# Three linear stages on one core: the product with w_out, three token blocks of 256 plain and nine by Strassen's seven block products

## The chip, the core and the metric

The kernel runs on one core of a Trainium2 chip, in one launch. Times are device microseconds (us) of that core, from a profiled execution or from timed runs. A change of about 0.2% of the time is what a measurement of this kernel can tell from no change.

## What is computed

Three stages in float32: a linear-attention recurrence over q, k, v (4 batches, 8 heads, 768 tokens of 64 values), a soft mixture of 8 experts with 4 slots each, and a gated two-layer network. The change lies in the last one:

```
def _moe2_ref(x, w_in, w_out):          # x: 3072 x 512, w_in: 512 x 2048, w_out: 2048 x 512
    h = x @ w_in
    g = h * (1.0 / (1.0 + np.exp(-1.702 * h)))
    return g @ w_out                    # 3072 x 512
```

The x of this stage is c @ slot_out, where c is 3072 tokens x 32 slots and slot_out is 32 x 512; so h is c @ (slot_out @ w_in), a product over 32 slots only.

## The kernel before

All engines run instruction streams written out by hand, and meet at semaphores; nothing is scheduled by a planner. The program's first 160 us are the attention and the experts; their instructions are not touched. Then:

- `g_parts` (L600) and `g_sum` (L608) make slot_out @ w_in in four pieces of 512 columns. ScalarE (`store_g_high`) and VectorE (`stack_g`, L946) store each as a rounded high part and the remainder in `gst`, stacked over partitions so that one pass of TensorE adds both.
- `hidden(t, f)` (L615) is one matmul of 512 columns: 128 rows of h (index f, 16 of them) for 512 tokens (block t, 6 of them), into one of two PSUM banks.
- ScalarE's `gate` (L768) writes the sigmoid `sg`, VectorE's `gated` (L959) the product `gf` = h times `sg`, ScalarE's `gated_high` (L773) its rounding `ghi` (fp32r), and VectorE's `gated_low` (L965) the remainder `glo`.
- `output(t, f)` (L622): for each of the four tiles of 128 tokens, three matmuls of 512 columns, high x high, high x low and low x high, all accumulating in that tile's PSUM bank over f = 0 to 15. The stationary operand is a 128 x 128 piece of `ghi` or `glo`, the moving one a 128 x 512 piece of `whi` or `wlo`, the two parts of w_out; ScalarE's `split_hi` and VectorE's `split_lo` make those during block 0.
- `token_block(t)` (L660) runs `hidden(t, f + 2)` and then `output(t, f)`. So TensorE's stream is 1 + 12 passes of 512 columns for each f. Blocks 1 to 5 are hardware loops. `store_out` copies the four banks to `ot` at f = 1 of the next block, ScalarE two, VectorE two, and SP's queue sends them.

Weights of 128 x 128 are loaded for every pass (PEld in the profile). GpSimd (POOL) does nothing from 136 us on.

Of the kernel before, what the change touches and what calls it, by code (L numbers as in the profile page):

```python
# [42 lines left out]
TB = 512  # L43
NTB = N // TB
JT = TB // P
EPS = 1e-9
GATE = 1.702
# [15 lines left out]
def build(nc, qkv, phi, w1, w2, w_in, w_out, decay, qtab_d, small_d, out):  # L63
    with ExitStack() as ctx:
# [11 lines left out]
        def sem(name):  # L76
# [24 lines left out]
        gpart = at("gpart", [512], base + SLOT + 8192)  # L101
# [31 lines left out]
        QF, HF = FT2 // 4, FT2 // 2  # L133
        wins = [at(f"win_{n}", [KT, 512], base + o) for n, o in
                enumerate((6 * SLOT, 6 * SLOT + SLOT // 2, 0, SLOT // 2))]
        w_at = (MISC, MISC + 8192, MISC + 24576, MISC + 32768)
        wraw = [at(f"wraw_{n}", [QF, D], o) for n, o in enumerate(w_at)]
        wlo = [at(f"wlo_{n}", [QF, D], o, F32R) for n, o in enumerate(w_at)]
        whi = [slot(f"whi_{n}", i, [2 * QF, D], F32R) for n, i in enumerate((2, 3))]


        ghi = at("ghi", [4, TB], base + 4 * SLOT, F32R)
        glo = at("glo", [4, TB], base + 4 * SLOT + SLOT // 2, F32R)
        sg = at("sg", [2, TB], base + 5 * SLOT)
# [21 lines left out]
        wout_in = [sem(f"wout_in{n}") for n in range(4)]  # L166
# [71 lines left out]
        def _(sp):  # L238
# [83 lines left out]
            sp.dma_start(wins[0][:], w_in[0]).then_inc(win_in[0], 16)  # L322
            sp.wait_ge(w2_done, 2)
            sp.dma_start(wraw[0][:], w_out[0]).then_inc(wout_in[0], 16)
            for n in range(1, 4):
                if n == 2:
                    sp.wait_ge(cT_done, TILES // 4)
                sp.dma_start(wins[n][:], w_in[n]).then_inc(win_in[n], 16)
                sp.dma_start(wraw[n][:], w_out[n]).then_inc(wout_in[n], 16)

            with sp.Fori(0, NTB) as t:
                for j in range(JT):
                    sp.wait_ge(ot_ready[j % 2], 2 * t + j // 2 + 1)
                    sp.dma_start(out[t * JT + j], ot[:, j, :]).then_inc(out_sent, 16)
# [3 lines left out]
        def _(pool):  # L338
# [36 lines left out]
            nc.gpsimd.memset(hT[0][:], 0.0).then_inc(hT_zeroed, 1)  # L375

        @block.tensor
        def _(pe):
# [221 lines left out]
            def g_parts(n):  # L600

                pe.wait_ge(win_in[n], 16)
                for k in range(KT):
                    last = pe.matmul(bank[32 * k:32 * k + 32, 2, :], sloutT[:, k, :], wins[n][:, k, :],  # L604
                                     start=True, stop=True)
                last.then_inc(gpart_done, 1)

            def g_sum(n):  # L608

                pe.wait_ge(gpart_stored, n + 1)  # L610
                pe.matmul(bank[:, 3, :], i44, gpart[:], start=True, stop=True).then_inc(g_done, 1)  # L611

            def hidden(t, f):  # L615
                v = t * FT2 + f
                if needed(v - 1):
                    pe.wait_ge(gf_ready, v - 1)
                pe.matmul(bank[:, f % 2, :], gst[:, P * f:P * f + P], cT[:, bass.ts(t, TB)],  # L619
                          start=True, stop=True).then_inc(h2_done, 1)  # L620

            def output(t, f):  # L622

                v = t * FT2 + f
                first = isinstance(v, int) and v == 0
                lo = wlo[f // QF][:, f % QF, :]
                hi = whi[f // HF][:, f % HF, :]
                parts = ((ghi, hi), (ghi, lo), (glo, hi))
                pe.wait_ge(ghi_ready, v + 1)
                if not first:  # L630
                    pe.wait_ge(glo_ready, v + 1)

                order = [(j, i) for i in range(3) for j in range(JT)] if first else \
                        [(j, i) for j in range(JT) for i in range(3)]
                for j, i in order:
                    if first and i == 1 and j == 0:
                        pe.wait_ge(wlo_ready, 1)
                    if first and i == 2 and j == 0:
                        pe.wait_ge(glo_ready, 1)
                    if f == 0 and i == 0 and needed(2 * t - 1 + j // 2):  # L640
                        pe.wait_ge(ot_ready[j % 2], 2 * t - 1 + j // 2)
                    left, right = parts[i]
                    last = pe.matmul(bank[:, 4 + j, :], left[:, f % 4, P * j:P * j + P], right,  # L643
                                     start=(f == 0 and i == 0), stop=(f == FT2 - 1 and i == 2))
                    if f == FT2 - 1 and i == 2:
                        last.then_inc(out_done, 1)
# [13 lines left out]
            def token_block(t):  # L660
                first = isinstance(t, int) and t == 0
                for f in range(FT2):
                    if f + 2 < FT2:
                        if first and (f + 2) % 4 == 0:
                            pe.wait_ge(g_stored, (f + 2) // 4 + 1)
                        hidden(t, f + 2)
                    elif not isinstance(t, int) or t < NTB - 1:
                        hidden(t + 1, f + 2 - FT2)
                    if first and f in (0, 5, 9):
                        g_sum(f // 4 + 1)  # L670
                    if first and f in (3, 7):
                        g_parts(f // 4 + 2)
                    if first and f > 0:
                        pe.wait_ge(wlo_ready, f + 1)
                    output(t, f)

            token_block(0)
            with pe.Fori(1, NTB - 1) as t:
                token_block(t)
            token_block(NTB - 1)  # L680

        @block.scalar
        def _(act):
# [62 lines left out]
            nc.scalar.activation(col[:, 5:6], ident[:, 0:1], ACT.Sigmoid)  # L746
# [5 lines left out]
            def store_g_high(n):  # L752
                act.wait_ge(g_done, n + 1)
                copy(gst[:, 512 * n:512 * n + 512], bank[:, 3, :]).then_inc(g_high, 1)

            def split_hi(f):

                if f % QF == 0:
                    act.wait_ge(wout_in[f // QF], 16)
                copy(whi[f // HF][:, f % HF, :], wraw[f // QF][:, f % QF, :]).then_inc(whi_ready, 1)  # L760

            def store_g_parts(n):
                act.wait_ge(gpart_done, n + 1)
                if n > 0:
                    act.wait_ge(g_done, n)
                copy(gpart[:], bank[:, 2, :]).then_inc(gpart_stored, 1)

            def gate(t, f):  # L768
                v = t * FT2 + f
                act.wait_ge(h2_done, v + 1)  # L770
                nc.scalar.activation(sg[:, f % 2, :], bank[:, f % 2, :], ACT.Sigmoid, scale=GATE).then_inc(sg_ready, 1)  # L771

            def gated_high(t, f):  # L773
                act.wait_ge(gf_ready, t * FT2 + f + 1)
                copy(ghi[:, f % 4, :], gf[:, f % 2, :]).then_inc(ghi_ready, 1)

            def store_out(t):
                if needed(64 * t):
                    act.wait_ge(out_sent, 64 * t)
                for j in (0, 2):  # L780
                    act.wait_ge(out_done, 4 * t + j + 1)
                    copy(ot[:, j, :], bank[:, 4 + j, :]).then_inc(ot_ready[0], 1)
# [5 lines left out]
            store_g_high(0)  # L788
            store_cT(4)
            store_cT(5)  # L790
            act.wait_ge(w2_done, E)
            for f in range(FT2):
                gate(0, f)
                split_hi(f)
                if f in (0, 5, 9):
                    store_g_parts(f // 4 + 1)
                gated_high(0, f)
                if f in (1, 6, 10):
                    store_g_high(f // 4 + 1)
# [247 lines left out]
```

## Time and profile before

| | us |
|---|---|
| median of 3 runs (lowest, highest) | 464.82 (464.19, 465.07) |
| the profiled execution, its own time | 464.29 |
| its span from first to last instruction | 462.4 |
| TensorE (PE) matmuls busy | 451.8 |
| weight loads (PEld) busy | 359.1 |
| VectorE (DVE) busy | 225.2 |
| ScalarE (ACT) busy | 184.6 |
| GpSimd (POOL) busy | 49.5 |

A busy PE is not a PE at its peak, because matmuls overlap: the distance between the starts of two matmuls says what one costs, not its duration. A row of the merged timeline with xN covers N instructions, from the start of the first to the end of the last.

### The profile page before, as it was taken

How to read it: one execution, taken by the hardware profiler on the slowest of the kernel's cores; microseconds unless marked ns; L12 is line 12 of the kernel's file. 1: busy time of each engine (PE TensorE's matmuls, PEld its weight loads, DVE VectorE, ACT ScalarE, POOL GpSimd, SP SyncE). 2: the span in 40 equal slices, each digit the busy share in tenths (PEclk: the TensorE clock that was granted, in tenths of full speed). 3: DMA queues.
4: the chain of work that ended last, by engine and by line, in shares of the span. 5: the costliest groups of instructions: out<-in, count | busy, mean ns of one | idle time of the engine just before them, and what ended most of it. 6: DMA issues, size and time to landing. Idle time of an engine off the chain costs nothing.

```text
span 462.4 us, 8435 instructions
## 1 busy us (share of the span) xinstructions
PE 451.8 (98%) x3358; PEld 359.1 (78%) x3358; DVE 225.2 (49%) x399; ACT 184.6 (40%) x342; POOL 49.5 (11%) x52
## 2 busy tenths in 40 slices
PE   6999999999899999999999999999999999999997
PEld 6898889898743257778888888888888888888885
DVE  1554736565371047666544454445444544454442
ACT  1223333333212076655544454444444444454442
POOL 2535425253010000000000000000000000000000
PEclk9999999999999999999999999999999999999999
DMA  8999999999989995000200020002000200020002
GB/s 300 309 410 394 407 369 414 401 373 403 341 303 390 426 378 220 1 0 0 93 0 2 0 91 0 0 0 91 0 0 0 91 0 0 0 91 1 0 1 91
DMA packets 17453, 73.88 MB, mean 160 GB/s; under 512 B 1936, under 2 KB 2192, under 8 KB 12944
## 3 DMA queue, kind: packets, MB, share of 16 engines
q1 hardware_dynamic: 17136, 72.69, 40.7%
q10 hardware_dynamic: 288, 0.77, 0.5%
q8 instruction: 22, 0.36, 0.3%
q14 instruction: 7, 0.06, 0.0%
HBM read 67.16 MB, written 6.29 MB: 159 GB/s over the span
## 4 chain that ended last, share of the span: by engine, by line
PE 96%; DMA 2%; ACT 1%; DVE 0%; issue 0%; SPq 0%; ACTq 0%
PE bank L643 57%; PE bank L386 6%; PE bank L411 5%; PE bank L619 5%; PE bank L398 4%; PE bank L549 3%; PE bank L579 3%; PE bank L436 3%; PE bank L427 2%; PE bank L445 2%; DMA ring<-in_qkv_dram 2%; PE bank L514 1%; PE bank L456 1%; PE bank L611 1%; PE bank L451 1%; PE bank L604 1%
## 5 line engine op out<-in xcount | busy, mean ns | idle before, releaser
L643 PE MATMUL bank<-whi,ghi 128*128 128x512 f32 x384 | 151.0, 394 | 0.0
L643 PE MATMUL bank<-whi,glo 128*128 128x512 f32 x384 | 149.0, 389 | 0.0
L643 PE MATMUL bank<-wlo,ghi 128*128 128x512 f32 x384 | 149.0, 389 | 0.0
L962 DVE TENSOR_TENSOR gf<-bank,sg 128x512 f32<-128x512 f32 x96 | 66.3, 691 | 67.5 <-ACT sg L771 67.2
L969 DVE TENSOR_TENSOR glo<-gf,ghi 128x512 fp32r<-128x512 f32 x96 | 66.5, 693 | 64.9 <-ACT ghi L688 64.9
L771 ACT ACTIVATE sg<-bank 128x512 f32<-128x512 f32 x96 | 57.3, 597 | 80.3 <-PE bank L619 80.3
L688 ACT ACTIVATE ghi<-gf 128x512 fp32r<-128x512 f32 x96 | 60.8, 633 | 66.9 <-DVE gf L962 66.9
L643 PEld LDWEIGHTS bank<-whi,ghi 128*128 128x128 f32 x384 | 72.1, 188 | 18.7 <-issue 2.4
L643 PEld LDWEIGHTS bank<-wlo,ghi 128*128 128x128 f32 x384 | 72.1, 188 | 15.2 <-issue 0.5
L643 PEld LDWEIGHTS bank<-whi,glo 128*128 128x128 f32 x384 | 72.1, 188 | 15.1
L817 DVE TENSOR_TENSOR probs<-bank,dmask 128x512 f32<-128x512 f32 x48 | 30.9, 686 | 29.6 <-PE bank L386 29.6
L619 PE MATMUL bank<-cT,gst 128*128 (+1 forms) x96 | 37.4, 391 | 0.9 <-DVE gst L950 0.5
L386 PE MATMUL bank<-ring 64*128 64x128 f32 x384 | 28.8, 291 | 2.7 <-DMA ring<-in_qkv_dram 2.7
L688 ACT ACTIVATE x<-bank 128x512 f32<-128x512 f32 x24 | 14.3, 598 | 42.7 <-PE bank L436 42.7
L362 POOL TENSOR_TENSOR qd<-ring,qtab 128x512 f32<-128x512 f32 x20 | 25.6, 1279 | 41.8 <-PE bank L386 38.4
L386 PEld LDWEIGHTS bank<-ring 64*128 64x128 f32 x384 | 24.1, 193 | 7.4 <-issue 4.2
L829 DVE TENSOR_TENSOR state<-bank,small 64x256 f32<-64x256 f32 x40 | 16.9, 422 | 24.0 <-PE bank L427 23.3
L411 PE MATMUL bank<-probs,ring 128*64 128x128 f32 x384 | 26.9, 284 | 0.0
L353 POOL TENSOR_TENSOR kd<-ring,small 128x512 f32<-128x512 f32 x20 | 20.9, 1045 | 23.4 <-DMA ring<-in_qkv_dram 16.8
L398 PE MATMUL bank<-qd,state 128*128 128x128 f32 x160 | 22.4, 283 | 0.7 <-issue 0.7
L688 ACT ACTIVATE xT<-bank 128x512 f32<-128x512 f32 x24 | 14.3, 597 | 21.8 <-PE bank L411 21.8
L619 PEld LDWEIGHTS bank<-cT,gst 128*128 128x128 f32 x96 | 17.9, 188 | 5.6 <-issue 1.2
(99 smaller groups left out, 312.4 us busy)
## 6 DMA issues: line engine op xcount, KB each, us to landing
ring<-in_qkv_dram SPq DMA_DIRECT2D x44, 512.0 KB, 7.2
w1a<-in_w_dram SPq DMA_DIRECT2D x16, 1024.0 KB, 9.2
w<-in_w_dram SPq DMA_DIRECT2D x11, 1024.0 KB, 9.8
out_dram<-ot SPq DMA_DIRECT2D x24, 256.0 KB, 2.1
w<-in_w_dram SPq DMA_DIRECT2D x10, 512.0 KB, 7.6
win<-in_w_in_dram SPq DMA_DIRECT2D x4, 1024.0 KB, 13.4
wraw<-in_w_out_dram SPq DMA_DIRECT2D x4, 1024.0 KB, 13.3
ring<-in_qkv_dram SPq DMA_DIRECT2D x4, 256.0 KB, 7.2
```

The source lines that it names most:

```text
L353: nc.gpsimd.tensor_tensor(kd[:, (5 * b + c) % 2, :].rearrange("p (h d) -> p h d", h=H), k.rearrange("p (h d) -> p h d", h=H), ktab[:, c, : ...
L362: nc.gpsimd.tensor_tensor(qd[:, g % 2], qT, qtab[:], ALU.mult).then_inc(qd_ready, 1)
L386: last = pe.matmul(heads(j)[:, p, :], kT[64 * j:64 * j + 64, p, :], qT[64 * j:64 * j + 64, p, :], start=True, stop=True)
L398: pe.matmul(ps_y[:, p, :], state[:, p, :], qd[:, g % 2, p, :], start=(p == 0), stop=False, skip_group_check=True)
L411: last = pe.matmul(ps_y[64 * j:64 * j + 64, p, :], v[:, 64 * h:64 * h + 64], probs[:, g % 2, j, p, :], start=(c == 0 and p == 0), stop=(p ...
L619: pe.matmul(bank[:, f % 2, :], gst[:, P * f:P * f + P], cT[:, bass.ts(t, TB)], start=True, stop=True).then_inc(h2_done, 1)
L643: last = pe.matmul(bank[:, 4 + j, :], left[:, f % 4, P * j:P * j + P], right, start=(f == 0 and i == 0), stop=(f == FT2 - 1 and i == 2))
L688: return nc.scalar.activation(dst, src, ACT.Copy)
L771: nc.scalar.activation(sg[:, f % 2, :], bank[:, f % 2, :], ACT.Sigmoid, scale=GATE).then_inc(sg_ready, 1)
L817: nc.vector.tensor_tensor(probs[:, g % 2, j], heads(j), dmask[:, j], ALU.mult).then_inc(probs_ready, 1)
L962: nc.vector.tensor_tensor(gf[:, f % 2, :], bank[:, f % 2, :], sg[:, f % 2, :], ALU.mult).then_inc(gf_ready, 1)
L969: nc.vector.tensor_tensor(glo[:, f % 4, :], gf[:, f % 2, :], ghi[:, f % 4, :].bitcast(F32), ALU.subtract).then_inc(glo_ready, 1)
```

## The change

Tokens are now taken in 12 blocks of 256 and the 2048 rows of h in 8 pairs of 128: 96 steps n = 8 t + f. `hidden(n)` is two matmuls of 256 columns into the halves of bank 0, and the gate is one activation of ScalarE (`Gelu_apprx_sigmoid`) that writes `z`, four 128 x 128 pieces (two tiles of tokens, two of h); `gated` on VectorE is gone. With the outputs as 2 x 2 blocks of 128 tokens x 256 columns:

- Blocks 0 to 2 (`plain_step`): 12 passes of 512 columns a step, as before.
- Blocks 3 to 11 (`product_step`): Strassen's scheme in its form with shared sums. GpSimd (`gate_sums`) adds four more pieces of `z`, VectorE made four sums of pieces of w_out (`weight_sums`) during blocks 1 and 2, and TensorE runs seven products of three passes of 256 columns. Two products share a PSUM region where only their sum is wanted. After a block ScalarE copies two regions out (`store_p4`, `store_p1`), and VectorE adds up the output in seven steps (`combine`, `combine_rest`).
- w_out comes in 8 pieces of 512 KB, w_in in four of 1 MB, in another order and partly earlier; w_out's parts are made by one instruction of 1024 elements a pair of rows instead of one of 512 a row. `ot` has two tiles, and nothing is a hardware loop any more.

```diff
-TB = 512
+TB = 256
+HP = FT2 // 2
+STEPS = NTB * HP
+HD = D // 2
+PLAIN = 3
+FIRST = PLAIN * HP
+P1, P2, P3, P4, P5, P6, P7 = (0, 1), (2, 3), (6, 2), (1, 7), (3, 4), (5, 6), (4, 5)
...
+            def gate_sums(n):
+                a = z[n % 4]
+                v = n - FIRST + 1
+                pool.wait_ge(gated, n + 1)
+                nc.gpsimd.tensor_tensor(a[:, 4, :], a[:, 0, :], a[:, 2, :], ALU.add).then_inc(s1_ready, 1)
+                pool.wait_ge(s1_ready, v)
+                nc.gpsimd.tensor_tensor(a[:, 5:7, :], a[:, 0:8:4, :], a[:, 1:2, :].broadcast_to([P, 2, P]),
+                                        ALU.subtract).then_inc(s2_ready, 1)
+                pool.wait_ge(s2_ready, v)
+                nc.gpsimd.tensor_tensor(a[:, 7, :], a[:, 3, :], a[:, 6, :], ALU.subtract).then_inc(s4_ready, 1)
...
+            def product(n, which, to, opens, done=None):
+                t, f = divmod(n, HP)
+                a, b = which
+                hi, lo = whi[f][b // 4][:, b % 4, :], wlo[f][b // 4][:, b % 4, :]
+                parts = ((ghi[n % 4][:, a, :], hi), (ghi[n % 4][:, a, :], lo), (glo[n % 4][:, 1 + a, :], hi))
...
+            def product_step(n):
...
+                if f == HP - 1:
+                    product(n, P4, p4, True, p4_done)
+                product(n, P1, bank[:, 1 + s, low], True)
+                product(n, P2, bank[:, 1 + s, high], False, p12_done)
+                if 0 < f < HP - 1:
+                    product(n, P4, p4, True)
+                if n + 3 < STEPS:
+                    hidden(n + 3)
+                pe.wait_ge(ghi_b, n - FIRST + 1)
+                pe.wait_ge(glo_b, n - FIRST + 1)
+                product(n, P6, bank[:, 2 + s, low], True)
+                product(n, P7, bank[:, 2 + s, high], False, p67_done)
+                product(n, P5, bank[:, 3 + s, low], True)
+                product(n, P3, bank[:, 3 + s, high], False, p53_done)
+                if f == 0:
+                    if t > PLAIN:
+                        pe.wait_ge(c4_stored, t - PLAIN)
+                    product(n, P4, p4, True)
...
             pe.wait_ge(sloutT_stored, 1)
             g_parts(0)
             turn_c(3)
             g_sum(0)
+            g_parts(1)
             turn_c(4)
             turn_c(5)
             pe.wait_ge(g_stored, 1)
-            hidden(0, 0)
-            hidden(0, 1)
-            g_parts(1)
+            hidden(0)
+            g_sum(1)
+            hidden(1)
             pe.wait_ge(cT_stored, TILES // 4)
...
+            for n in range(FIRST, STEPS):
+                t, f = divmod(n, HP)
+                gate(n)
+                if n > FIRST:
+                    high_b(n - 1)
+                high_a(n)
...
+            def low_a(n):
+                dve.wait_ge(ghi_a, n + 1)
+                dve.wait_ge(s2_ready, n - FIRST + 1)
+                dve.wait_ge(s4_ready, n - FIRST + 1)
+                nc.vector.tensor_tensor(glo[n % 4][:, 1:4, :], z[n % 4][:, 1:4, :], ghi[n % 4][:, 0:3, :].bitcast(F32),
+                                        ALU.subtract).then_inc(glo_a, 1)
...
+            def combine_rest(t):
+                s, u = 3 * (t % 2), t - PLAIN + 1
+                low, high = slice(0, HD), slice(HD, D)
+                dve.wait_ge(p53_done, u)
+                nc.vector.tensor_tensor(ot[:, 1, low], bank[:, 3 + s, low], u1[:], ALU.add).then_inc(u3_ready, 1)
+                dve.wait_ge(u2_ready, u)
+                dve.wait_ge(c4_stored, u)
+                nc.vector.tensor_tensor(ot[:, 0, high], c4[:], ot[:, 0, low], ALU.add).then_inc(c21_ready, 1)
+                dve.wait_ge(c21_ready, u)
+                nc.vector.tensor_tensor(ot[:, 0, low], bank[:, 3 + s, low], ot[:, 0, low], ALU.add).then_inc(out_ready[0], 1)
+                dve.wait_ge(u3_ready, u)
+                nc.vector.tensor_tensor(ot[:, 1, low], bank[:, 3 + s, high], ot[:, 1, low], ALU.add).then_inc(out_ready[1], 1)
...
+            for n in range(FIRST):
+                t, f = divmod(n, HP)
+                low(n)
+                if n == 0:
+                    stack_g(1)
+                if n == 2:
+                    stack_g(2)
+                if n == 5:
+                    stack_g(3)
+                if 0 < n < HP:
+                    split_weights(n)
```

`glo` lies in the same bytes as `z`, so `low_a` also waits until GpSimd has read the pieces that it overwrites.

TensorE, one step before, somewhere in blocks 1 to 4 (the rest of its 12 passes repeat the last three rows):

```order
L619 MATMUL bank<-cT,gst 128x512 [waits gf_ready]
L643 MATMUL bank<-whi_112,ghi 128x512 [waits glo_ready,ghi_ready]
L643 MATMUL bank<-wlo_108,ghi 128x512
L643 MATMUL bank<-whi_112,glo 128x512
L643 MATMUL bank<-whi_112,ghi 128x512
```

TensorE, start of the first step (f = 0) of a block from 4 to 11 of the change (L686 is `hidden`, L739 is `product`; `wthi` and `wtlo` are the parts of the weight sums):

```order
L739 MATMUL bank<-whi_118,ghi_158 128x256 [waits ghi_a,glo_a,out_ready_second,out_ready_first]
L739 MATMUL bank<-wlo_134,ghi_158 128x256
L739 MATMUL bank<-whi_118,glo_154 128x256
L739 MATMUL bank<-whi_118,ghi_158 128x256
L739 MATMUL bank<-wlo_134,ghi_158 128x256
L739 MATMUL bank<-whi_118,glo_154 128x256
L686 MATMUL bank<-cT,gst 128x256 [waits gated]
L686 MATMUL bank<-cT,gst 128x256
L739 MATMUL bank<-wthi_119,ghi_158 128x256 [waits glo_b,ghi_b]
```

In place of 13 passes of 512 columns for 512 tokens and one row of h, 23 passes of 256 columns stand for 256 tokens and two rows of h, with a second wait in the middle of the step.

VectorE, blocks 3 to 11, around the end of a block (L1147 is `low_a`, L1152 `low_b`, L1167 to L1171 `combine`, L1178 to L1185 `combine_rest`):

```order
L1147 TENSOR_TENSOR glo_156<-z_152,ghi_160 128x384 [waits s4_ready,s2_ready,ghi_a]
L1167 TENSOR_TENSOR ot<-bank,c_162 128x256 [waits out_sent,c1_stored]
L1169 TENSOR_TENSOR u_164<-bank,c_162 128x256 [waits p67_done]
L1171 TENSOR_TENSOR ot<-bank,u_164 128x256 [waits u1_ready]
L1152 TENSOR_TENSOR glo_156<-z_152,ghi_160 128x512 [waits ghi_b]
L1147 TENSOR_TENSOR glo_157<-z_153,ghi_161 128x384 [waits s4_ready,s2_ready,ghi_a]
L1178 TENSOR_TENSOR ot<-bank,u_164 128x256 [waits p53_done]
L1181 TENSOR_TENSOR ot<-c_163,ot 128x256 [waits c4_stored,u2_ready]
L1183 TENSOR_TENSOR ot<-bank,ot 128x256 [waits c21_ready]
L1185 TENSOR_TENSOR ot<-bank,ot 128x256 [waits u3_ready]
```

Before, two instructions for each step stood there, `gated` and `gated_low`, and two copies for each block.

GpSimd, whose stream ended before with the row L375 (`hT`); now 216 rows follow (L431, L433 and L436 are `gate_sums`):

```order
L422 MEMSET hT_high 128x1024 [waits slin_done]
L424 MEMSET hT_low 128x1024 [waits h_done]
L431 TENSOR_TENSOR z_150<-z_150 128x128 [waits gated]
L433 TENSOR_TENSOR z_150<-z_150 128x256 [waits s1_ready]
L436 TENSOR_TENSOR z_150<-z_150 128x128 [waits s2_ready]
```

All three for a step wait on one another, and VectorE's `low_a` waits for the last.

## Rows read from the trace of the kernel before

**Rows 1.** The page: span, busy time, granted clock, chain that ended last
```profile
span 462.4 us, 8435 instructions
PE 451.8 (98%) x3358; PEld 359.1 (78%) x3358; DVE 225.2 (49%) x399; ACT 184.6 (40%) x342; POOL 49.5 (11%) x52
PEclk9999999999999999999999999999999999999999
PE 96%; DMA 2%; ACT 1%; DVE 0%; issue 0%; SPq 0%; ACTq 0%
```
**Rows 2.** Timeline of PE: start us, us, engine, line; block 0, then block 2
```profile
205.10 0.39 PE L619 MATMUL bank<-cT,gst 128*128 128x512 f32 x1
...
213.94 0.39 PE L619 MATMUL bank<-cT,gst 128*128 128x512 f32 x1
...
299.93 0.39 PE L643 MATMUL bank<-whi,ghi 128*128 128x512 f32 x1
...
302.65 0.39 PE L619 MATMUL bank<-cT,gst 128*128 x1
```
**Rows 3.** Windows, one block: busy us of each engine (count), clock, DMA share, GB/s
```profile
262.80:309.90 47.10, 47.10 (x208) 38.78 (x208) 23.07 (x35) 20.66 (x34) 0.00 (x0) 1.00 0.06 22
```
**Rows 4.** Timeline of PEld: eight loads of 128 columns, for passes of 128 and of 32
```profile
61.24 0.97 PEld L398 LDWEIGHTS bank<-qd,state 128*128 128x128 f32 x8
...
129.19 0.97 PEld L542 LDWEIGHTS bank<-small,acc 128*128 128x128 f32 x8
```
**Rows 5.** Groups by form: busy us, mean ns of one, idle before
```profile
L398 PEld LDWEIGHTS bank<-qd,state 128*128 128x128 f32 x160 | 19.6, 192 | 2.2 <-ACT xT L688 0.9 <-issue 0.2
```
**Rows 6.** Chain in order of time, block 0: start us, us, what
```profile
187.74 0.86 PE bank L611 x2
...
194.52 0.99 PE bank L604 x8
```
**Rows 7.** Groups by form, of VectorE, ScalarE and GpSimd
```profile
L969 DVE TENSOR_TENSOR glo<-gf,ghi 128x512 fp32r<-128x512 f32 x96 | 66.5, 693 | 64.9 <-ACT ghi L688 64.9
L688 ACT ACTIVATE ghi<-gf 128x512 fp32r<-128x512 f32 x96 | 60.8, 633 | 66.9 <-DVE gf L962 66.9
L771 ACT ACTIVATE sg<-bank 128x512 f32<-128x512 f32 x96 | 57.3, 597 | 80.3 <-PE bank L619 80.3
L362 POOL TENSOR_TENSOR qd<-ring,qtab 128x512 f32<-128x512 f32 x20 | 25.6, 1279 | 41.8 <-PE bank L386 38.4 <-DMA qtab<-in_qtab_dram 3.4
L353 POOL TENSOR_TENSOR kd<-ring,small 128x512 f32<-128x512 f32 x20 | 20.9, 1045 | 23.4 <-DMA ring<-in_qkv_dram 16.8 <-DMA small<-in_small_dram 6.6
L688 ACT ACTIVATE lt<-bank 128x128 f32<-128x128 f32 x24 | 6.6, 277 | 9.7 <-PE bank L445 9.7
L942 DVE COPY slout<-bank 128x512 f32<-128x512 f32 x1 | 0.7, 691 | 13.6 <-PE bank L579 13.6
L944 DVE COPY sloutT<-bank 128x128 f32<-128x128 f32 x1 | 0.3, 292 | 1.2 <-PE bank L597 1.2
L1041 POOL MEMSET const-float32-1.0<- 128x1 f32 x1 | 0.1, 99 | 0.0
```
**Rows 8.** Timeline, from slot_out to the first full step of block 0
```profile
163.84 1.06 PE L604 MATMUL bank<-win,sloutT 128*32 128x512 f32 x8
...
166.59 1.04 PE L589 MATMUL bank<-small,cst 128*128 128x128 f32 x8
166.79 0.60 ACT L688 ACTIVATE gst<-bank 128x512 fp32r<-128x512 f32 x1 [0.66 <-PE bank L611]
...
167.42 0.69 DVE L950 TENSOR_TENSOR gst<-bank,gst 64x512 fp32r<-64x512 f32 x1 [3.65 <-ACT gst L688]
...
174.33 0.39 PE L619 MATMUL bank<-cT,gst 128*128 128x512 f32 x1
```
**Rows 9.** Timeline of the last microseconds
```profile
458.62 0.39 PE L643 MATMUL bank<-whi,glo 128*128 128x512 f32 x1
459.05 0.69 DVE L977 COPY ot<-bank 128x512 f32<-128x512 f32 x1 [0.60 <-PE bank L643]
```

More of the change, by code:

```diff
@@ L622, in output @@
[L622 to L645, printed above, removed]
-                        last.then_inc(out_done, 1)
@@ new lines, in g_sum, with hidden @@
+            def g_sum(i):
+                pe.wait_ge(gpart_stored, i + 1)
+                pe.matmul(bank[:, (3, 6, 5, 7)[i], :], i44, gpart[:], start=True, stop=True).then_inc(g_done, 1)
+            def hidden(n):
+                t, f = divmod(n, HP)
+                if n > 0:
+                    pe.wait_ge(gated, n)
+                for j in range(2):
+                    at_f = P * (2 * f + j)
+                    last = pe.matmul(bank[:, 0, TB * j:TB * j + TB], gst[:, at_f:at_f + P],
+                                     cT[:, TB * t:TB * t + TB], start=True, stop=True)
+                last.then_inc(h2_done, 1)
@@ new lines, in product @@
+            def product(n, which, to, opens, done=None):
[3 more added lines that the diff above has]
+                parts = ((ghi[n % 4][:, a, :], hi), (ghi[n % 4][:, a, :], lo), (glo[n % 4][:, 1 + a, :], hi))
+                for i, (left, right) in enumerate(parts):
+                    last = pe.matmul(to, left, right, start=(opens and f == 0 and i == 0),
+                                     stop=(f == HP - 1 and i == 2), skip_group_check=True)
+                if done is not None and f == HP - 1:
+                    last.then_inc(done, 1)
@@ L654, in _ @@
             pe.wait_ge(g_stored, 1)
-            hidden(0, 0)
-            hidden(0, 1)
-            g_parts(1)
+            hidden(0)
+            g_sum(1)
+            hidden(1)
             pe.wait_ge(cT_stored, TILES // 4)
[L660 to L680, printed above, removed]
+            for n in range(FIRST):
+                plain_step(n)
+            for n in range(FIRST, STEPS):
+                product_step(n)
         @block.scalar
@@ L768, in gate, with store_g_parts @@
[L768 to L775, printed above, removed]
-            def store_out(t):
[L778 to L782, printed above, removed]
+            def store_g_parts(i):
+                act.wait_ge(gpart_done, i + 1)
+                if i > 0:
+                    act.wait_ge(g_done, i)
+                copy(gpart[:], bank[:, (2, 7, 4, 6)[i], :]).then_inc(gpart_stored, 1)
@@ L986, in _, with stack_g @@
[L986 to L992 removed]
+            def stack_g(i):
+                at_n = 512 * i
+                low = gst[64:128, at_n:at_n + 512]
+                dve.wait_ge(g_high, i + 1)
+                nc.vector.tensor_tensor(low, bank[64:128, (3, 6, 5, 7)[i], :], low.bitcast(F32),
+                                        ALU.subtract).then_inc(g_stored, 1)
@@ new lines, in _ @@
+            for n in range(FIRST, STEPS):
+                t, f = divmod(n, HP)
+                if n > FIRST:
+                    low_b(n - 1)
+                low_a(n)
+                if n == FIRST:
+                    split_sums(HP - 1)
+                if t == PLAIN and f == 2:
+                    store_out(t - 1)
+                if t > PLAIN and f == 2:
+                    combine(t - 1)
+                if t > PLAIN and f == 3:
+                    combine_rest(t - 1)
+            low_b(STEPS - 1)
@@ L995, in constants @@
+            combine(NTB - 1)
+            combine_rest(NTB - 1)
 def constants():
```

355 lines of the change are left out of this document (246 added, 109 removed).

## The prediction

> **What bounds the kernel now.** I read the page first. The reader is to see a TensorE that is busy for 98% of the span, at the full granted clock, and a chain of waits that is 96% TensorE [rows 1]. Then the timeline, for what a step costs: three steps of `hidden` plus `output` take 213.94 - 205.10 = 8.84 us, 2.947 us each, and the 12 passes of one step 302.65 - 299.93 = 2.72 us, 0.2267 us each [rows 2]. Then the window of one whole block: 47.10 us for 16 steps, without idle time of TensorE, VectorE busy for 23.07, ScalarE for 20.66, GpSimd for nothing [rows 3]. So in this stage the number of passes times the distance between them is the time, and about half of the other three engines is free. Everything before 163.8 us stays as it is.
>
> **The price of a pass of 256 columns** carries the prediction, and no row of this kernel has one with 128 x 128 weights. A pass of 512 stands 226.7 ns after the one before; at 2.4 GHz its columns alone take 213.3, so 13.4 are over. Three bounds:
> - From below, by the loads. Eight loads of 128 columns span 0.97 us, both where passes of 128 columns follow and where passes of only 32 do [rows 4]; one load lasts 0.19 [rows 5], so they stand (0.97 - 0.19) / 7 = 111.5 ns apart. A pass with its own weights is not cheaper than that.
> - If all of the 13.4 ns belongs to each pass, whatever its length: 106.7 + 13.4 = 120 ns.
> - If it goes with the columns: 113.4 ns. The slower float32 passes lean to this side: one of 512 columns costs 0.43 us [rows 6], one of 128 at most 0.1115, which leaves at most 5 ns that don't scale.
>
> I take 116 ns, between the last two, and keep 111.5 and 120 for the range. That the load of the next weights lies beside the running pass is shown by rows 4: otherwise load and pass would add to over 200 ns. The Trainium skill, TensorE: Matmul & The Clock Gate, Back-to-back issue gap, gives N / 2.4 + 2.5 ns, 109 ns for 256 columns, against which its 216 for 512 is lower than the 226.7 here; by it the sum below would be 12 us lower still, but the loads of rows 4 forbid it.
>
> **The sum**, against the profiled execution:
> 1. Product steps. 13 passes of 512 columns, 2.947 us, become 21 + 2 = 23 passes of 256: 23 x 0.116 = 2.668 us. 72 steps: -20.1 us (-27.5 at 111.5 ns, -13.4 at 120).
> 2. Plain steps. One pass of 512 becomes two of 256 in 24 steps: 24 x (0.232 - 0.227) = +0.1 us.
> 3. Start. Before, `gst` is ready at 168.1 and 12 output passes are through at 174.33 [rows 8]. Now `g_parts(1)` stands ahead of two transposes on TensorE (about 1 us, the 1.06 of rows 8), so the first `hidden` starts at about 168.5. What is late next is ScalarE: behind the copies of `cT` its queue has the first weights' high part, 1024 elements in one instruction. By (597 - 277) / 384 = 0.83 ns an element [rows 7] that is 1.06 us. So: copies until 169.6, weights until 170.7, gate (0.60) until 171.3, `high` (0.63) until 172.0, VectorE's `low` (0.69) until 172.7. TensorE starts its first step at 172.8, and 12 passes end at 175.5 without what is interleaved: +1.1 us.
> 4. Two stalls in block 0. `g_sum` and `g_parts` cost what they did [rows 6]. But VectorE's `stack_g(2)`, queued after step 2's `low`, waits for a copy that follows `g_sum(2)` in step 1, and behind it stands the low part of step 2's weights, 1024 elements or 1.22 us at 1.04 ns each (from 691 and 292 ns [rows 7]). Worked from 172.8: `g_sum(2)` ends at 179.3, the copy at 180.0, `stack_g` at 180.7, the weights at 181.9; TensorE could start step 2 at 180.7. In step 4 it waits in the same way for `stack_g(3)`, from 191.1 to 192.3. Together +2.4 us; 0 to 5 for the range.
> 5. End. Before, one copy of 0.69 us follows the last matmul, which starts at 458.62 [rows 9]. Now `combine_rest` follows: four instructions of 256 columns, each about 0.42 us (midway between 292 and 691 ns), with three hand-overs, 1.9 us; the last matmul is itself 0.1 shorter. +1.1 us.
> 6. What costs nothing, and its cover. ScalarE has 597 + 633 + about 530 ns a product step, 1.8 of 2.67 us; the 0.39 us copies fit. VectorE has `low_a` (384 elements, 0.56 us) and `low_b` (0.69), 1.25 us a step, and 3 us a block for the sums. GpSimd's three instructions: from 99 ns for nothing and 1279 for 512 elements [rows 7], 2.30 ns an element, so 0.40 + 0.69 + 0.40 = 1.5 us (1.25 by the 1045 ns row). `hidden(n + 3)` ends 1.4 us into step n, and the first operands of step n + 3 are needed 6.6 us later; gate, `gate_sums` and `low_a` in a row take 2.7 us, `low_b` has over 4 us. In blocks 1 and 2 VectorE's weight sums add 1.4 us a step to 0.7, of 2.95. Two output tiles for each block go out under the next.
>
> Sum: -20.1 + 0.1 + 1.1 + 2.4 + 1.1 = -15.4 us. 464.3 - 15.4 = 448.9; the median of the runs stands 0.5 above the profiled execution, so **449.4 us**. With pass prices and stalls at their ends this case spans 441.5 to 458.
>
> **Rivals.**
> *VectorE and GpSimd exclude each other.* Before, GpSimd is idle in this stage [rows 3], and its 512-element rows come from a stage in which VectorE reads PSUM and one tile; so nothing shows what happens when both read two tiles of SBUF, which `low_a`, `low_b` and all of `gate_sums` do. If one waits for the whole of the other, a step needs 1.49 + 1.25, plus four hand-overs of 0.04 and one such instruction of `combine_rest` a block: 2.95 us; TensorE waits for `glo`, since `low_a` must follow the third sum. Against the forecast's 2.668 that is +20.3 us, so **470 us**, slower than before. It decides from 2.67 us a step, and the sign turns at 2.88. With GpSimd's lower price (1.25) it needs 2.7 and costs nearly nothing, and the same holds if they exclude each other only while elements stream; its own range is 452 to 476. The Trainium skill, SBUF — State Buffer, Who interferes with whom, says that a VectorE instruction with two SBUF inputs contends with a GpSimd instruction that reads SBUF, and that the second one blocks until the first finishes. No run so far shows it here. 27%.
>
> *Pass and load hinder each other.* The full 13.4 ns and the 4.8 ns by which rows 4 exceed a bare 106.7 add up: 125 ns. Then a product step is 2.88 us and the time 464.5 to 465, no change. For it: both are near their limit for the first time in this kernel's fast passes. Against it: in rows 4 loads stand 111.5 ns apart with long and with short passes alike. 8%.
>
> The change does what it says: TensorE's stream has 21 product passes in a step, and all are of 256 columns.
>
> **How the numbers follow.** Forecast 65%, its time the predicted one. The range must leave out at most 2 in 10: it starts at 442, the forecast with loads as the limit, and goes to 466, which takes in the second rival and the better half of the first. 0.2% of the time, 0.9 us, is about what a measurement can tell. Faster: 0.65, plus 0.07 of the first rival and 0.02 of the second, 0.74. Same: 0.04. Slower: 0.22, nearly all of it the first rival.
>
> **What would show it.** In the profile after: starts of product passes 116 ns apart (111 to 120), steps of 2.67 us, no idle time of the loads before L739; the weight loads near 95% busy in that stage. VectorE's `low_a` at 560 ns and GpSimd's rows at 400, 690 and 400 ns as they would be alone. If GpSimd's or VectorE's rows are longer and TensorE waits for VectorE's `glo`, the first rival holds; if passes without a wait stand 125 ns apart, the second. Idle time of TensorE near 181 and 191 us shows term 4, four VectorE instructions after the last matmul term 5. The forecast is wrong if waits in blocks 3 to 11 exceed 2 us in all, or if the product steps are not where the gain comes from.

## The result and the profile after

| | before | changed |
|---|---|---|
| median (lowest to highest) | 464.50 (464.04 to 465.07), 4 runs | 457.69 (456.60 to 459.81), 4 runs |
| profiled execution, its span | 464.29, 462.4 | 456.82, 454.6 |

The ratio is 0.9858, with a 95% interval from 0.9816 to 0.9900: 6.6 us faster by it, where 15.4 were forecast. A second set of five runs, against nine of the kernel before (e9 below), gave 0.9828 (0.9807 to 0.9849).

The page of the changed kernel:

```profile
span 454.6 us, 10022 instructions
PE 438.3 (96%) x4102; PEld 382.6 (84%) x4102; DVE 242.2 (53%) x453; ACT 216.3 (48%) x423; POOL 198.3 (44%) x268
PE 93%; ACT 2%; DMA 2%; DVE 1%; issue 1%; POOL 0%; SPq 0%; DVEq 0%; POOLq 0%
```

TensorE is still the chain, but 93% of it instead of 96 [rows 1]: something now waits for ScalarE. The windows of the change say where (columns as in [rows 3]):

```profile
174.00:178.00 4.00, 4.00 (x20) 2.15 (x20) 0.93 (x2) 2.11 (x4) 0.00 (x0) 0.83 0.79 320
178.00:182.00 4.00, 3.44 (x15) 2.20 (x13) 1.81 (x3) 2.66 (x5) 0.00 (x0) 1.00 0.04 16
194.00:251.70 57.70, 57.70 (x274) 48.22 (x272) 38.04 (x57) 35.00 (x53) 3.69 (x5) 1.00 0.05 19
300.00:449.80 149.80, 149.80 (x1250) 149.80 (x1249) 86.17 (x155) 85.53 (x171) 106.77 (x156) 1.00 0.07 26
```

From 194 us on TensorE has no idle time. In the product steps the weight loads (second busy time) cover the whole window: 149.80 of 149.80. Block 0, 170 to 194, has idle time, and until 178 a clock under 1.0. The timeline of the same kernel's TensorE in a product step of block 6, where [rows 2] had passes 227 ns apart:

```profile
334.01 0.28 PE L739 MATMUL bank<-wthi,ghi 128*128 128x256 f32 x1
334.13 0.28 PE L739 MATMUL bank<-wtlo,ghi 128*128 128x256 f32 x1
334.25 0.28 PE L739 MATMUL bank<-wthi,glo 128*128 128x256 f32 x1
...
336.05 0.28 PE L739 MATMUL bank<-wthi,ghi 128*128 128x256 f32 x1
```

334.01 to 336.05 is 17 passes (15 here and between, and two of `hidden`): 0.120 us each. So a product step is 23 x 0.120 = 2.76 us. The first product pass of all starts at 251.70 and the last at 449.81.

A plain step costs 2.98 us instead of 2.947. Timeline of one in block 1:

```profile
215.94 0.40 PE L712 MATMUL bank<-whi,ghi 128*128 128x512 f32 x1
216.17 0.40 PE L712 MATMUL bank<-wlo,ghi 128*128 128x512 f32 x1
216.41 0.39 PE L712 MATMUL bank<-whi,glo 128*128 128x512 f32 x1
...
217.33 0.39 PE L712 MATMUL bank<-whi,ghi 128*128 128x512 f32 x1
...
218.69 0.40 PE L686 MATMUL bank<-cT,gst 128*128 128x256 f32 x2
```

The first six passes take 1.39 us, the last six 1.36, and the two of `hidden` 0.23. And block 0, the chain in order of time:

```profile
178.97 0.87 PE bank L678 x2
...
179.87 0.60 ACT gst L800
...
181.62 0.95 ACT whi L800
182.57 0.14 issue
182.71 1.62 PE bank L712 x6
...
192.39 0.71 DVE gst L1113
193.09 0.04 issue
193.14 0.50 PE bank L686 x2
```

The same places in the timelines of TensorE and of VectorE:

```profile
181.05 0.39 PE L712 MATMUL bank<-whi,glo 128*128 128x512 f32 x1
182.71 0.47 PE L712 MATMUL bank<-whi,ghi 128*128 128x512 f32 x1 [1.27 <-ACT whi L800]
...
191.97 0.39 PE L712 MATMUL bank<-whi,glo 128*128 128x512 f32 x1
193.14 0.50 PE L686 MATMUL bank<-cT,gst 128*128 128x256 f32 x2 [0.78 <-DVE gst L1113]
```

```profile
180.50 0.69 DVE L1113 TENSOR_TENSOR gst<-bank,gst 64x512 fp32r<-64x512 f32 x1 [2.16 <-ACT gst L800]
181.22 1.23 DVE L1119 TENSOR_TENSOR wlo<-wraw,whi 128x1024 fp32r<-128x1024 f32 x1
```

At 182.71 and 193.14 TensorE comes back from the two waits of term 4. A pass follows the one before after 0.23 us without a wait, so they cost 1.66 - 0.23 = 1.43 us and 1.17 - 0.23 = 0.94 us. The chain shown leads through ScalarE's row at 181.62, but that one rounds the weights of step 3, which step 2 does not need. What step 2 needed last was the low part of its own weights, in VectorE's queue from 181.22 to 182.45, right behind `stack_g(2)`, as worked out; e7 below takes it out of this place, and the wait is gone.

### The profile page after: what moved, and what is told of

It is laid out like the page before. It is cut to its first block, busy times and chain, and to the rows that moved or that the text cites. A ratio compares the mean times of both kernels' runs of the same rounds, so it can differ in the third digit from the quotient of the medians.

```text
span 454.6 us, 10022 instructions
## 1 busy us (share of the span) xinstructions
PE 438.3 (96%) x4102; PEld 382.6 (84%) x4102; DVE 242.2 (53%) x453; ACT 216.3 (48%) x423; POOL 198.3 (44%) x268
## 4 chain that ended last, share of the span: by engine, by line
PE 93%; ACT 2%; DMA 2%; DVE 1%; issue 1%; POOL 0%; SPq 0%; DVEq 0%; POOLq 0%
PE bank L739 40%; PE bank L712 14%; PE bank L450 5%; PE bank L475 5%; PE bank L686 5%; PE bank L462 4%; PE bank L613 3%; PE bank L643 3%; PE bank L500 3%; PE bank L491 2%; PE bank L509 2%; DMA ring<-in_qkv_dram 2%; PE bank L578 1%; PE bank L520 1%; PE bank L671 1%
## 5 line engine op out<-in xcount | busy, mean ns | idle before, releaser
L888 ACT ACTIVATE z<-bank 128x512 f32<-128x512 f32 x96 | 57.4, 598 | 100.9 <-PE bank L686 100.9
L431 POOL TENSOR_TENSOR z<-z 128x128 f32<-128x128 f32 x72 | 37.8, 525 | 149.4 <-ACT z L888 148.6
L800 ACT ACTIVATE ghi<-z 128x512 fp32r<-128x512 f32 (+1 forms) x168 | 90.0, 578 | 3.6 <-POOL z L436 2.6
L739 PE MATMUL bank<-wtlo,ghi 128*128 128x256 f32 x288 | 81.5, 283 | 0.0
L739 PE MATMUL bank<-wthi,ghi 128*128 128x256 f32 x288 | 81.5, 283 | 0.0
L739 PE MATMUL bank<-wthi,glo 128*128 128x256 f32 x288 | 81.5, 283 | 0.0
L1147 DVE TENSOR_TENSOR glo<-z,ghi 128x384 fp32r<-128x384 f32 x72 | 42.8, 595 | 70.6 <-POOL z L436 70.6
L433 POOL TENSOR_TENSOR z<-z 128x256 f32<-128x256 f32 x72 | 76.8, 1067 | 5.7
L739 PE MATMUL bank<-whi,ghi 128*128 128x256 f32 x216 | 61.1, 283 | 0.0
L739 PE MATMUL bank<-wlo,ghi 128*128 128x256 f32 x216 | 61.1, 283 | 0.0
L739 PE MATMUL bank<-whi,glo 128*128 128x256 f32 x216 | 61.1, 283 | 0.0
L1152 DVE TENSOR_TENSOR glo<-z,ghi 128x512 fp32r<-128x512 f32 x72 | 53.4, 742 | 13.0 <-ACT ghi L800 12.9
L739 PEld LDWEIGHTS bank<-wthi,glo 128*128 128x128 f32 x288 | 55.3, 192 | 0.0
L739 PEld LDWEIGHTS bank<-wthi,ghi 128*128 128x128 f32 x288 | 55.3, 192 | 0.0
L739 PEld LDWEIGHTS bank<-wtlo,ghi 128*128 128x128 f32 x288 | 55.3, 192 | 0.0
L686 PE MATMUL bank<-cT,gst 128*128 128x256 f32 x192 | 39.8, 289 | 1.9 <-ACT z L888 1.1
L739 PEld LDWEIGHTS bank<-wlo,ghi 128*128 128x128 f32 x216 | 41.5, 192 | 0.0
L739 PEld LDWEIGHTS bank<-whi,glo 128*128 128x128 f32 x216 | 41.5, 192 | 0.0
L739 PEld LDWEIGHTS bank<-whi,ghi 128*128 128x128 f32 x216 | 41.5, 192 | 0.0
L712 PE MATMUL bank<-whi,ghi 128*128 128x512 f32 x96 | 38.2, 397 | 2.3 <-ACT whi L800 1.3
```

The source lines that it names most:

```text
L431: nc.gpsimd.tensor_tensor(a[:, 4, :], a[:, 0, :], a[:, 2, :], ALU.add).then_inc(s1_ready, 1)
L433: nc.gpsimd.tensor_tensor(a[:, 5:7, :], a[:, 0:8:4, :], a[:, 1:2, :].broadcast_to([P, 2, P]), ALU.subtract).then_inc(s2_ready, 1)
L686: last = pe.matmul(bank[:, 0, TB * j:TB * j + TB], gst[:, at_f:at_f + P], cT[:, TB * t:TB * t + TB], start=True, stop=True)
L712: last = pe.matmul(bank[:, 1 + s + j, :], left, right, start=(f == 0 and k == 0 and i == 0), stop=(f == HP - 1 and k == 1 and i == 2))
L739: last = pe.matmul(to, left, right, start=(opens and f == 0 and i == 0), stop=(f == HP - 1 and i == 2), skip_group_check=True)
L800: return nc.scalar.activation(dst, src, ACT.Copy)
```

## The experiments

All are edits of the changed kernel. Diffs are cut to what they touch.

**e1_columns.** What does a pass of other lengths cost?

```diff
-last = pe.matmul(bank[:, 1 + s + j, :], left, right,
+last = pe.matmul(bank[:, 1 + s + j, 0:384], left, right[:, 0:384],
...
-last = pe.matmul(to, left, right, start=...
+last = pe.matmul(to[:, 0:128], left, right[:, 0:128], start=...
```

> The three parts of every plain pass move 384 columns instead of 512, of every product pass 128 instead of 256 (the other columns of the output are left out). Theory A, a fixed 13.3 ns on the stream of every fp32r pass: starts of the 384-column passes 160.0 + 13.3 = 173.3 ns apart, and the 128-column passes (53.3 + 13.3 = 66.7) held up by the weight loads at the 111.5 ns of the float32 rows. Theory B, the 120 ns of the 256-column passes are the floor of a weight load ahead of an fp32r pass: the 128-column passes stay at 120 ns, the 384-column ones are at 173. Rival C, short fp32r passes run at a quarter of the rate: 128 columns take 213 ns or more.

Timeline of e1, plain passes and product passes:

```profile
215.27 0.33 PE L712 MATMUL bank<-wlo,ghi 128*128 128x384 f32 x1
...
216.31 0.33 PE L712 MATMUL bank<-wlo,ghi 128*128 128x384 f32 x1
...
299.98 0.27 PE L739 MATMUL bank<-wtlo,ghi 128*128 128x128 f32 x1
...
301.76 0.27 PE L739 MATMUL bank<-whi,glo 128*128 128x128 f32 x1
```

Six passes of 384 columns in 1.04 us, 173.3 ns each, and sixteen of 128 in 1.78 us, 111 ns each. Theory A: 256, 384 and 512 columns at 120.0, 173.3 and 226.7 ns are a straight line, 53.3 ns for 128 columns at 2.4 GHz plus a fixed 13.3, until the loads' 111 ns is higher. The floor of the loads is not what makes 120, and no pass is slowed for being short.

**e2_narrow.** Does the fixed part belong to the load of 128 columns?

```diff
-last = pe.matmul(to, left, right, start=...
+last = pe.matmul(to[0:32], left[:, 0:32], right, start=...
```

(and the same in the plain steps)

> The stationary operand of every plain and product pass has 32 columns instead of 128 (96 of 128 rows of the output are left out), so the load is shorter. Theory A, the excess belongs to the pass: 226.7 ns for 512 columns and 120 ns for 256 remain. Theory B, it belongs to the load of 128 columns: about 216 and 109 ns.

Timeline of e2 (the L686 rows are `hidden`, once in each step):

```profile
215.20 0.40 PE L712 MATMUL bank<-whi,glo 128*32 128x512 f32 x1
...
216.36 0.39 PE L712 MATMUL bank<-wlo,ghi 128*32 128x512 f32 x1
...
299.84 0.40 PE L686 MATMUL bank<-cT,gst 128*128 128x256 f32 x2
...
302.55 0.40 PE L686 MATMUL bank<-cT,gst 128*128 128x256 f32 x2
...
305.20 0.40 PE L686 MATMUL bank<-cT,gst 128*128 128x256 f32 x2
```

Five passes of 512 take 1.16 us, 232 ns each; whole plain steps take 3.00 us, no less than in the change. Two product steps take 5.36 us, 2.68 each in place of 2.76; without the 0.24 us of `hidden` that is 116 ns a pass in place of 120. With a quarter of the weights to load nothing went to 216 or 109. So at 256 columns about 4 of the 13.3 ns go with the width of the load, at 512 nothing measurable does; theory A holds for the larger part only.

**e3_all_plain.** The change without its products: `PLAIN = 12`, no weight sums, the end as in a plain block.

```diff
-PLAIN = 3
+PLAIN = 12
...
-                if t > 0 and n % 2 == 1:
-                    split_sums((n - HP) // 2)
...
-            combine(NTB - 1)
-            combine_rest(NTB - 1)
+            store_out(NTB - 1)
```

> All twelve blocks plain, the rest of the change kept (blocks of 256 tokens, one activation for the gate, new loads, new order at the start). If the product steps are the whole gain (theory): 72 steps of 2.98 instead of 2.76 us, +15.8 us, less 1 us at the end, so about 471.5 us, 1.5% slower than the kernel before. If the gain came from the gate, the loads or the blocks (rival): at most 464 us.

470.39 us (469.92 to 471.06), ratio 1.0117 (1.0091 to 1.0143): the product steps are the whole gain. Between the profiled spans 468.9 and 454.6 lie 14.3 us, 72 steps of 2.98 - 2.76 = 15.8 less about 1 at the end. All else in the change costs 5 to 6 us.

**e4_keep_clock.** In the change's profile the granted clock is 0.83 from 174 to 178 us and 0.75 in the four before. TensorE had been idle from 169.05 to 170.12 and again for 1.0 us before its first output pass.

```diff
             g_sum(1)
+            keep_clock_at(4)
             hidden(1)
             pe.wait_ge(cT_stored, TILES // 4)
+            keep_clock_at(5)
```

(each a float32 product of the identity with itself, into bank 1)

> Nine small products with the identity into an unused bank fill TensorE's two idle times ahead of block 0. Theory: the stretch at 1.2 GHz near 173 us is gone, the granted clock is 1.0 or nearly so in each run, the median is 1 to 2 us under the change's 457.7 and the runs lie closer together. Rival: the clock falls for another reason, and the time stays at 457 to 460 us.

456.82 us (455.83 to 457.06), ratio 0.9819 (0.9798 to 0.9841). The window from 166 to 178 us, in the change and in e4:

```profile
166.00:178.00 12.00, 9.95 (x47) 5.38 (x44) 5.50 (x7) 8.92 (x15) 0.00 (x0) 0.86 0.95 388
166.00:178.00 12.00, 11.69 (x70) 7.42 (x68) 5.48 (x7) 9.79 (x17) 0.00 (x0) 1.00 1.02 415
```

The runs lie within 1.2 us, those of the change within 3.2 and, in e9, within 2.6. The median's gain over the change (0.3 to 0.9 us, 1 to 2 expected) is inside the intervals. The profiles say more, counted from the first `g_parts`, so that what lies ahead of it drops out: 454.6 - 163.01 = 291.6 us to the end in the change, 454.6 - 164.57 = 290.0 in e4. e5 below had neither filling products nor a fall of the clock, and took 289.9. So the fall cost about 1.6 us. The spans hide it, because e4 came to `g_parts` 1.56 us later, after a granted clock of 0.79 in its first 16 us, where the change had 1.0. Over all 13 profiles `g_parts` began at 162.9 to 163.1 where that clock was 1.0, at 163.8 to 164.9 where it was 0.89, and at 164.6 and 165.2 where it was 0.79. Over all profiles: without the filling products the clock fell there in six of eight (change, e1, e2, e3, e9, e11; not e5, e6), with them in none of four (e4, e7, e8, e10). That the idle times cause the fall is likely by this, not shown: it did not fall in each run without the products.

**e5_no_sums and e6_one_more_sum.** The first rival.

```diff
-nc.gpsimd.tensor_tensor(a[:, 4, :], a[:, 0, :], a[:, 2, :], ALU.add)
+nc.gpsimd.memset(a[:, 4, :], 0.0)
```

(e5, likewise the other two)

```diff
                                         ALU.subtract).then_inc(s2_ready, 1)
+                nc.gpsimd.tensor_tensor(more[n % 4][:], a[:, 0:8:4, :], a[:, 1:2, :].broadcast_to([P, 2, P]),
+                                        ALU.subtract)
```

(e6)

> GpSimd's three sums of a step are memsets of the same pieces (it writes, reads nothing; the sums are left out). Theory: they were hidden, so the product steps stay at 2.76 us and the time at the change's; VectorE's low_a and low_b lose their long cases (845 and 1225 ns at most in the change) and stay at 0.56 and 0.69 us. Rival, the sums hold TensorE back somewhere: the time falls by over 1 us.

> GpSimd does the middle sum of 256 elements twice in each product step, the second time into unused memory, so it has 0.46 + 0.73 + 0.73 + 0.45 = 2.4 us of work by its fastest cases. Theory, the two engines hinder each other only in part: GpSimd becomes the bound at 2.9 to 3.2 us a step, +10 to +32 us. Rival, each waits for the whole of the other: 2.4 + 1.25 us and hand-overs, 3.7 us or more a step, +68 us or more. If neither: 2.76 us a step and no change.

e5: 457.38 us, one run, and product steps of 2.76 us as before; the sums are fully hidden. VectorE's `low_a` and `low_b` now take at most 557 and 693 ns, where the change had up to 845 and 1225. e6: 473.92 us; its product stage runs from 251.0 to 467.2, 3.0 us a step. The rows that show the two engines meeting, of the change (groups) and of e6 (groups; line numbers there are higher by one or three):

```profile
L433 POOL TENSOR_TENSOR z<-z 128x256 f32<-128x256 f32 x72 | 76.8, 1067 | 5.7
L1152 DVE TENSOR_TENSOR glo<-z,ghi 128x512 fp32r<-128x512 f32 x72 | 53.4, 742 | 13.0 <-ACT ghi L800 12.9
L431 POOL TENSOR_TENSOR z<-z 128x128 f32<-128x128 f32 x72 | 37.8, 525 | 149.4 <-ACT z L888 148.6
L436 POOL TENSOR_TENSOR z<-z 128x128 f32<-128x128 f32 x72 | 34.2, 475 | 5.6
```

```profile
L1155 DVE TENSOR_TENSOR glo<-z,ghi 128x512 fp32r<-128x512 f32 x72 | 80.7, 1121 | 0.0
L436 POOL TENSOR_TENSOR more<-z 128x256 f32<-128x256 f32 x72 | 79.1, 1099 | 0.0
```

A sum of 256 elements takes 734 ns at its shortest and 1130 in the median of the change; `low_b` takes 693 ns when alone and 1121 on average in e6. So the engines do hinder each other, in both directions. But in e6 a step holds 2.38 us of GpSimd at its shortest and 1.25 us of VectorE, 3.63 with no hand-over, and takes 3.0. Excluding each other for whole instructions is ruled out; they do it in part. In the change GpSimd is busy for 2.07 us of 2.76.

**e7_tight_start.** e4, and block 0 in another order.

```diff
 (ScalarE)
             for i in range(2):
                 store_cT(i)
+            split_weights(0)
             store_cT(2)
...
+                if n == 5:
+                    store_g_high(3)
                 gate(n)
 (VectorE)
+                if n == 5:
+                    stack_g(3)
                 low(n)
...
                 if 0 < n < HP:
                     split_weights(n)
+                if n == 2:
+                    stack_g(2)
```

> e4_keep_clock, and in block 0 the orders changed: ScalarE rounds the first weights before the third copy of cT, VectorE splits step 2's weights ahead of stack_g(2), ScalarE's store_g_high(3) and VectorE's stack_g(3) stand ahead of step 5's gate and low. Theory: the first step starts 0.9 us sooner and the waits of 1.66 and 1.17 us near 181 and 192 us are gone, 3.7 us less than e4_keep_clock, about 453 us. Rival: what is late next takes their place, over 455.5 us.

454.48 us (453.41 to 455.01), ratio 0.9765 (0.9742 to 0.9788), 2.3 us under e4, where 3.7 were expected. Both waits are gone. The first step came later, not sooner, 8.78 us after `g_parts` instead of 8.63 in e4: `split_weights(0)`, moved ahead, stood still until its piece of w_out had landed. And the filling products cost some of it: the step's last operand was ready at 173.12, but they kept TensorE until 173.66. The chain of e7:

```profile
146.17 19.08 DMA wraw<-in_w_out_dram
...
165.34 1.06 ACT whi L806
166.39 0.48 ACT cT L806
```

**e8_two_plain.** e7 with `PLAIN = 2`. GpSimd makes the eight weight sums during block 0, and ScalarE and VectorE split one in each step of block 1.

```diff
-PLAIN = 3
+PLAIN = 2
...
+            for p in range(HP):
+                w, s = wraw[p], wt[p]
...
+                nc.gpsimd.tensor_tensor(s[:, 0:2, :], w[:, 0:1, :].broadcast_to([P, 2, HD]), w[:, 1:3, :],
...
-                if t > 0 and n % 2 == 1:
-                    split_sums((n - HP) // 2)
+                if t > 0:
+                    split_sums(n - HP)
```

> e7_tight_start with two plain blocks instead of three; GpSimd makes the weight sums during block 0, ScalarE and VectorE split one of them in each step of block 1. Theory: 8 more steps of 2.76 instead of 2.98 us, 1.8 us less than e7_tight_start. Rival: GpSimd's reads hinder VectorE in block 0, where it has little room, and the gain is gone.

452.18 us (451.16 to 453.22), ratio 0.9719 (0.9695 to 0.9742), with e10 the fastest of the study that computes the whole result: 2.3 us under e7 (1.8 expected), and faster than both kernels by intervals that don't touch. Timelines of e8's TensorE and VectorE in step 5 of block 0:

```profile
192.12 0.39 PE L722 MATMUL bank<-whi,glo 128*128 128x512 f32 x1
192.73 0.47 PE L722 MATMUL bank<-whi,ghi 128*128 128x512 f32 x1 [0.22 <-DVE wlo L1136]
193.04 0.39 PE L722 MATMUL bank<-wlo,ghi 128*128 128x512 f32 x1
```

```profile
190.72 1.75 DVE L1136 TENSOR_TENSOR wlo<-wraw,whi 128x1024 fp32r<-128x1024 f32 x1
192.46 1.72 DVE L1157 TENSOR_TENSOR glo<-z,ghi 128x512 fp32r<-128x512 f32 x1
```

The pass at 192.73 comes 0.61 us after the one before, for VectorE's low part of the weights, which took 1.75 us with GpSimd's sums beside it (1.22 from 181.22 in the change), and the next 0.31 after it; in step 6 the same distances are 0.52 and 0.31. Against 0.23 each that is 0.8 us.

**e9_change_again** and **e10_best**, on one chip.

> The change itself, for a comparison on one chip with the next kernel: 456.5 to 458.5 us, ratio to the kernel before 0.982 to 0.986. The granted clock of its runs differs (0.987 to 1.0 so far); theory: each run under 1.0 has one or two stretches of 3.4 us at 1.2 GHz, one of them at the start of block 0.

457.16 us (455.71 to 458.34) with clocks of 0.990 to 0.998. In e9's profile block 0 also starts later for another reason: `g_parts(1)` waits for w_in's second piece, issued at 146.94 and there at 167.36, where in the first profile it ran at 165.87.

```diff
             store_g_high(0)
+            split_weights(0)
             store_g_parts(1)
...
-                dve.wait_ge(p53_done, u)
-                nc.vector.tensor_tensor(ot[:, 1, low], ...
                 dve.wait_ge(u2_ready, u)
                 dve.wait_ge(c4_stored, u)
                 nc.vector.tensor_tensor(ot[:, 0, high], c4[:], ot[:, 0, low], ...
+                dve.wait_ge(p53_done, u)
+                nc.vector.tensor_tensor(ot[:, 1, low], ...
```

(e10 against e8, which has `split_weights(0)` ahead of the third copy of `cT`; and two filling products fewer)

> e8_two_plain, but ScalarE rounds the first weights after g_high(0) (in e7 and e8 its place ahead of the third cT copy made it wait for the piece of w_out until 165 us), seven filling products instead of nine, and combine_rest makes its c4 sum before it waits for the last product. Theory: first step 1 to 2 us sooner, the end 0.4 us shorter, 450.0 to 451.0 us. Rival: the start is set by the chain over cT and gst in any case, and the time stays within 0.5 us of e8_two_plain's 452.2.

452.11 us (451.37 to 454.37), ratio 0.9736 (0.9711 to 0.9762): the time of e8, as the rival had it, but not for the rival's reason. By the profiles the first step came 7.97 us after `g_parts`, in e8 9.04: the 1 us of the theory was had. It was lost again: TensorE waited before the pass at 192.87 for the high part of step 5's weights, 1.0 us longer than a pass takes, and `g_parts` itself began 0.6 us later than in e8, which no edit of e10 explains. At the end VectorE still had all seven sums in a row behind ScalarE's copy, so the order among them saved nothing.

**e11_bf16.** Does the fixed part belong to fp32r?

```diff
+left, right = left.bitcast(mybir.dt.bfloat16)[:, 1:2 * P:2], right.bitcast(mybir.dt.bfloat16)[:, 1:2 * HD:2]
 last = pe.matmul(to, left, right, start=...
```

> All output and product passes read only the upper half of each float32 value as bf16, from the same tiles (lower 16 bits left out), same counts of columns. Theory, the fixed 13.3 ns belong to fp32r passes: passes of 256 columns 107 to 112 ns apart, of 512 about 216. Rival, they belong to any pass with weights of its own: 120 and 227 ns as in the change.

448.06 us, one run. Timeline of e11:

```profile
299.87 0.28 PE L741 MATMUL bank<-whi,glo 128*128 128x256 bf16 x1
...
300.55 0.28 PE L741 MATMUL bank<-wthi,glo 128*128 128x256 bf16 x1
```

Six passes in 0.68 us, 113 ns, near the loads' 111 (whole product steps take 2.63 us, 114 ns a pass); those of 512 columns stood 225 ns apart, against 227. Neither expectation: at 256 columns fp32r looks guilty, at 512 it doesn't. Both operands were read at a step of two values here, which may cost something itself. What makes the 13.3 ns stays open: at 256 columns a narrower load takes away about 4 of them (e2), this edit about 6.

## Why the prediction missed

TensorE's passes and the distance between them are the time, as forecast; the distance was sized wrong, and one cost was left out. By the spans of the two profiled executions, 462.4 and 454.6:

| term | forecast | measured |
|---|---|---|
| 1 product steps | -20.1 | 72 x (2.76 - 2.947) = -13.5 |
| 2 plain steps | +0.1 | 24 x (2.98 - 2.947) = +0.8 |
| 3 start | +1.1 | +0.7 (8.59 us from the first `g_parts` to the first step, 8.96 forecast) |
| 4 two waits in block 0 | +2.4 | 1.43 + 0.94 = +2.4 |
| 5 end | +1.1 | 4.8 instead of 3.8 us after the last start, +1.0 |
| granted clock in block 0 | not in it | +1.7 |
| before `g_parts` | 0 | -0.8 |
| sum | -15.4 | -7.7 (the spans differ by 7.8) |

The row before the sum is luck of one execution: it reached `g_parts` at 163.01, the one before at 163.84, with a granted clock of 1.0 against 0.89 in the first 16 us. In all other profiles with 0.89 there, `g_parts` begins at 163.86 or later (under e4).

**The step that failed is the price of a pass, term 1.** I had the bounds right, 111.5 and 120 ns, and took 116; it is 120.0. 4 ns on 1656 passes are 6.6 of the 7.6 us missed. The reason for going under 120 was that the slower float32 passes [rows 4, 6] leave at most 5 ns that don't scale. e1 shows that fp32r passes have 13.3 ns whatever their length from 256 to 512 columns. The nearest row was the kernel's own fp32r pass, and I let a farther kind of pass speak against it. The Trainium skill, TensorE: Matmul & The Clock Gate, Back-to-back issue gap, gives 109 ns for 256 columns, as the gap of matmuls taken by themselves; no run here with such passes and 128 columns of weights came under 113 (e11).

**A cost was left out: the clock.** Term 3 has TensorE wait for operands before block 0, and prices the delay alone. The window from 166 to 178 us had a granted clock of 0.86; from 173.0 to 174.2 it was 0.50, 1.2 GHz. From 171.60 on, the first six passes took 2.50 us and the `g_parts` behind them 1.61, together 4.11; the same work from 182.71 on, at 2.4 GHz, took 1.46 and 0.99. That is the +1.7 of the table, and e4 finds 1.6 in another way. The four runs of the change follow their mean clock, to which a slow stretch in the first 16 us also counts: 456.6 us at 1.0, 459.8 at 0.987.

**Right:** that load and pass overlap (term 1), the places and the cause of both waits (e7 removes them by the order of the queues alone) and the size of each within 0.3 us, the end within 0.1 us, and that TensorE waits for nothing in blocks 3 to 11. Term 6 held in its result, but GpSimd's price was low: 0.525 + 1.067 + 0.475 = 2.07 us and not 1.5. The shortest cases, 0.453 + 0.734 + 0.453 = 1.64, say that 0.15 of it is fixed cost, more than a memset of one element shows [rows 7]; the other 0.43 came beside a busy VectorE. One end of the stated span is added up wrong: with the wait term at 0 too, the terms give 439.6, not 441.5. Nothing hangs on it.

**The rivals.** VectorE and GpSimd excluding each other did not happen: 27% for it were not absurd, since the contention is there (e6), but it is partial, and at 2.76 us a step there was room. The Trainium skill, SBUF — State Buffer, Who interferes with whom, calls such contention an exclusive lock; the measured 3.0 us for 3.63 us of work decide otherwise for these instructions. The second rival's 125 ns missed the measured 120.0 by 5 where my 116 missed it by 4; its sum of both excesses did not occur.

## What to carry to other kernels

An algorithm that saves arithmetic by smaller blocks pays TensorE's fixed time for each pass: here 21 passes of 256 columns cost 2.52 us where 12 of 512 cost 2.72, 7% saved instead of 12.5%. When a price lies between two bounds, take the one from the same kind of instruction. And when a change makes TensorE wait at the head of a dense stage, look at the clock after it and at what each single queue has behind its longest waits: a few reordered lines, nine filling products and one more block by Strassen's products gave 5 us (e8), nearly as much as the change. Compare two profiles from a point behind the start: the clock of the first 16 us alone moved them by 1 to 2 us.

## What the runs showed of the hardware

- fp32r passes with 128 x 128 weights, each loading its own: 111, 120.0, 173.3 and 226.7 ns from start to start for 128, 256, 384 and 512 columns, at a granted clock of 1.0. With 32 columns of weights, those of 256 columns stood 116 ns apart (e2).
- Plain passes in the first half of a step stood 229 to 236 ns apart in the change and in e3, in place of 227; before, only one pass of twelve did. The cause was not looked for.
- GpSimd's two-input sums in SBUF took 453 ns for 128 elements and 734 for 256 when VectorE left them alone, and 1130 ns for 256 beside a VectorE instruction with two SBUF inputs.
